# Retention, expert routing and a gated spatial layer on one core: first loads and routing reworked, unread products on TensorE in three waits

## What was changed

**First loads.** SP loads only pair 0's q decay (96 columns) first; its order per pair becomes q, k by width, k by token (five of six chunks), v, and the weight piece of the pair before. ACT starts the other small constants itself: the mask and state decay of the first pair, the first pair's k decay, the identity, then the gate, then the rest; the routing constants come from SP behind pair 1. Each load has its own semaphore. In pair 0, DVE scales one half of q and half of the other, POOL the rest, and DVE scales k. The identity's four copies for the gate are made by ACT, not loaded. The weight splits of pair n are made in pair n+1; those of the last pair by ACT in its last two steps and by DVE in routing.

**Turned rows** use two banks of the accumulator memory in turn.

**Routing.** The token number goes into `r_lanehot`; the operands of the 24 products change places, so slots come out on partitions, and the copy, the transpose and POOL's product go. POOL makes 5 of the 24, DVE 19. The slot table is copied before the other tables; the lists are copied after the first tile's split. PE turns the first tile straight from the gathered rows. Some routing scratch moves to other places, so that gathers may start while it is in use.

**Batch 0 of the last stage.** POOL waits for fewer stores (`early_stores`: the tiles of experts 0 to 6 and those of expert 7 that hold rows of batch 0), and POOL scales these rows.

**Unread products.** `keep_busy` issues 128x128x128 f32 products into a bank that nobody reads: 12 of zeros before the first scores, then of the identity in routing (10, 1, 3, 15, 3), before the first tile's turn (16) and before its product (5).

The diff, cut to its core:

```diff
-        turn_ps = ps[0:C, 5, 0:P + G]
+        turn_ps = [ps[0:C, 5, 0:P + G], ps[0:C, 7, 0:P + G]]
...
@@ sync
-            sp.dma_start(consts[:, 0:DECAYS - P], consts_dram[:, P:DECAYS]).then_inc(decays_in, 16)
+            sp.dma_start(consts[:, 0:C], consts_dram[:, P:P + C]).then_inc(q_decay_in, 16)
+            for n, (i, half, hp) in enumerate(PAIRS):
+                u = hp % 2
+                if n >= 2:
+                    sp.wait_ge(q_scaled, 2 * (n - 1))
+                ...
+                sp.dma_start(q_in[:, u, :], ...).then_inc(q_here[u], 16)
+                sp.wait_ge(out_ready, n * NC + NC)
+                sp.dma_start(k_in[:, hp, :], ...).then_inc(k_here[hp], 16)
+                sp.wait_ge(k_scaled, n + 1)
+                sp.dma_start(kn_in[:, u, 0:NC - 1, :], ...).then_inc(kn_here[u], 16)
+                sp.dma_start(v_in[:, hp, :, :], ...).then_inc(v_here[hp], 16)
+                if n == 1:
+                    sp.dma_start(consts[:, DECAYS - P:NCONST - P], consts_dram[:, DECAYS:NCONST]).then_inc(consts_in, 16)
+                if n:
+                    weights_in(*PAIRS[n - 1])
+            weights_in(*PAIRS[-1])
@@ gpsimd
+                        if n == 0:
+                            nc.gpsimd.tensor_tensor(
+                                q_blocks[0:DH, 0, 0, 0:S // 2]..., q_in[0:DH, 0, 0:S // 2]..., q_decay..., ALU.mult).then_inc(q_scaled, 2)
+                            pool.wait_ge(k_decay_in, 16)
+                            continue
...
-            nc.gpsimd.tensor_tensor(r_tiletok[:, :, :], r_tilehot[:, :, :], ..., ALU.mult).then_inc(tile_tok, 1)
+            pool.wait_ge(slots_split, 1)
+            for t in ON_POOL:
+                nc.gpsimd.tensor_scalar(r_lanehot[:, t, :], cc("lane_no", C), r_lane[:, t:t + 1], cc("token_no", C)[:, t:t + 1],
+                                        ALU.is_equal, ALU.mult).then_inc(lane_hot_rest, 1)
...
-            live = pool.value_load(live_stores[0:1, 0:1], min_val=16 * E, max_val=16 * TILES)
-            pool.wait_ge(y_stored, live)
+            early = pool.value_load(early_stores[0:1, 0:1], min_val=16 * E, max_val=16 * TILES)
+            pool.wait_ge(y_stored, early)
             hold(pool)
             gather(0)
+            for j in range(NJ):
+                R = ROWS[j]
+                pool.wait_ge(y_here[j], 16)
+                nc.gpsimd.tensor_scalar(y_in[0:R, j, :], y_in[0:R, j, :], prob_of[0:R, j, 0:1], None,
+                                        ALU.mult).then_inc(y_scaled_done, 1)
@@ tensor
+            def keep_busy(bank, operand, count):
+                for _ in range(count):
+                    nc.tensor.matmul(ps[:, bank, 0:P], operand, operand)
+
+            pe.wait_ge(state_zero, 1)
+            keep_busy(7, state[:, :, :].rearrange("p a d -> p (a d)"), 12)
...
-                pe.wait_ge(rows_copied, n * NC + c + 1)
+                if n or c:
+                    pe.wait_ge(rows_copied, n * NC + c)
...
+            keep_busy(6, ident[:, :], 10)
             pe.wait_ge(routed_code, 1)
...
+            keep_busy(6, ident[:, :], 15)
+            pe.wait_ge(slots_split, 1)
             nc.tensor.transpose(ps[0:NT, 6, 0:C], r_pos[:, :], ident[0:C, 0:C])
+            keep_busy(7, ident[:, :], 3)
+            pe.wait_ge(tile_hot, 1)
...
-                mm = nc.tensor.matmul(ps[0:TILE_COLS, 2, 0:P], r_tiletok[:, t, :], r_lanehot[:, t, :],
+                mm = nc.tensor.matmul(ps[:, 2, 0:TILE_COLS], r_lanehot[:, t, :], r_tilehot[:, t, :],
                                       start=t == 0, stop=t == NT - 1)
             mm.then_inc(pe_step, 1)
-            pe.wait_ge(routed_code, 5)
-            nc.tensor.transpose(ps[:, 3, 0:TILE_COLS], r_slots[:, :], ident[0:TILE_COLS, 0:TILE_COLS]).then_inc(pe_step, 1)
...
+            keep_busy(7, ident[:, :], 16)
             turn_x(0, True)
+            pe.wait_ge(tables_done, 1)
+            keep_busy(7, ident[:, :], 5)
             live_end = pe.value_load(expert_end[0:1, E - 1:E], min_val=1, max_val=TILES + 1)
             first_product(0)
+            pe.wait_ge(probs_done, 1)
+            nc.tensor.transpose(ps[0:NT, 6, C:2 * C], r_prob[:, :], ident[0:C, 0:C]).then_inc(pe_step, 1)
             turn_x(1)
@@ scalar
+            act.dma_start(consts[:, K_END - P:FIRST_END - P], ...).then_inc(inside_in, 16)
+            act.dma_start(consts[:, Q_END - P:Q_END], ...).then_inc(k_decay_in, 16)
+            act.dma_start(ident[:, :], consts_dram[:, 0:P]).then_inc(ident_in, 16)
...
+                if c < 2 and n:
+                    weights_hi(n - 1, c)
+                if c >= NC - 2 and n == NPAIRS - 1:
+                    weights_hi(n, c - (NC - 2))
@@ vector
+            nc.vector.tensor_tensor(q_blocks[DH:P, 0, 1, :]..., q_in[DH:P, 0, :]..., ...).then_inc(first_q, 1)
+            nc.vector.tensor_tensor(q_blocks[0:DH, 0, 0, S // 2:S]..., q_in[0:DH, 0, S // 2:S]..., ...).then_inc(first_q, 1)
+            nc.vector.tensor_tensor(k_dec[:, 0, :, :], kn_in[:, 0, 0:NC - 1, :], ...).then_inc(first_k, 1)
...
+            for part in range(2):
+                weights_lo(NPAIRS - 1, part)
             end = r_end[:, 1:1 + E]
+            dve.wait_ge(pe_step, 7)
+            V.tensor_copy(slot_token[:, :], ps[:, 2, 0:TILES]).then_inc(tables_ready, 1)
...
-            x_to(0, True)
             xt_lo_of(0)
             x_to(1)
+            dve.wait_ge(pe_step, 8)
+            V.tensor_copy(lists_sb[:, :, :].rearrange("t a p -> t (a p)"), ps[0:NT, 6, 0:2 * C]).then_inc(lists_ready, 1)
```

More of the change, by code:

```diff
@@ L191, in build @@
     r_experti = scratch("experti", [C, NT], I32)
-    r_before = scratch("before", [C, 1 + NT * E + NT])
     r_need = scratch("need", [C, E], I32)
     r_tiles = scratch("tiles", [C, E], I32)
-    r_end = scratch("end", [C, 1 + E])
     r_base = scratch("base", [C, E])
@@ L204, in build @@
     r_lanehot = scratch("lanehot", [C, NT, P], F32R)
-    r_tilehot = scratch("tilehot", [C, NT, TILE_COLS])
-    r_tiletok = scratch("tiletok", [C, NT, TILE_COLS], F32R)
-    r_slots = scratch("slots", [TILE_COLS, P])
-    NT_DVE = NT - NT // 6
+    r_tilehot = scratch("tilehot", [C, NT, TILE_COLS], F32R)
+    ON_POOL = range(0, NT, 5)
+    cursor[0] = rest + 4 * TILES * D
+    r_before = scratch("before", [C, 1 + NT * E + NT])
+    r_end = scratch("end", [C, 1 + E])
     r_done = scratch("done", [1, TILES, E])
@@ L218, in build @@
     r_sel = scratch("sel", [C, NT])
+    r_end_of_all = cursor[0]
     cursor[0] = rest
@@ L547, in _ @@
                     pool.sem_inc(x_gathered, 1)
+            pool.wait_ge(tables_done, 1)
+            hold(pool)
             with pool.Fori(2, E) as e:
@@ L752, in turn_x @@
             def turn_x(t, first=False):
-                pe.wait_ge(x_here, t + 1)
-                if not first:
+                if first:
+                    pe.wait_ge(x_gather[0], 16)
+                else:
+                    pe.wait_ge(x_here, t)
                     pe.wait_ge(xt_lo_done, t)
                 for k in range(KD):
-                    mm = nc.tensor.transpose(ps[:, 4, k * P:(k + 1) * P], x_cur[:, k * P:(k + 1) * P], ident[:, :])
+                    x = xg[:, 0, k * P:(k + 1) * P] if first else x_cur[:, k * P:(k + 1) * P]
+                    mm = nc.tensor.transpose(ps[:, 4, k * P:(k + 1) * P], x, ident[:, :])
                 mm.then_inc(xt_ready, 1)
@@ L1151, in _ @@
                     update_state(i, b2, hp, c)
-                if c in (2, 4):
-                    weights_lo(i, b2, hp, c // 2 - 1)
+                if c in (2, 4) and m > NC:
+                    weights_lo(pair(i, b2, hp) - 1, c // 2 - 1)
                 if c == 3 and m > NC:
```

226 lines of the change are left out of this document (139 added, 87 removed).

## The computation

```
scores = scale * q @ k^T                    # (4, 8, 576, 576)
ret = (scores * Dmat) @ v                   # Dmat = gamma^(i-j) for i >= j, else 0
```

```
e = fresh_e if s == 0 or local_gate[b, s] < 0.5 else prev_e
out[b, s] = p[e] * (relu(x[b, s] @ w1[e]) @ w2[e])
```

## The kernel as it stood

| | us |
|---|---|
| median of 3 runs | 699.59 |
| all runs | 697.4, 699.59, 703.6 |
| the profiled execution, its time | 700.63 |
| the profiled execution, its span | 698.9 |

### One profiled run, no edit

The page is one execution under the profiler, slowest core; times in us unless marked ns, Lnnn a source line. Parts: engine busy times, 40 slices in busy tenths (PEclk is TensorE's granted clock), DMA queues, the critical chain, the costliest instruction groups (busy, mean ns, idle before and its releaser), DMA issues.

```text
span 698.9 us, 13226 instructions
## 1 busy us (share of the span) xinstructions
PE 656.7 (94%) x4228; PEld 543.9 (78%) x4229; DVE 284.4 (41%) x606; ACT 219.2 (31%) x510; POOL 363.1 (52%) x226
## 2 busy tenths in 40 slices
PE   3999999935999999999999999969999999999997
PEld 2777777624788888888888888757998998998996
DVE  2566666682323322332433322335365075057041
ACT  1455555500221222222122221244434334144212
POOL 3654565225559999999999997757020011000000
PEclk9999999955999999999999999989999999999999
DMA  9999999206844434434343433332011002100102
GB/s 260 301 272 254 259 271 252 58 18 208 303 123 135 151 135 133 150 129 137 131 146 134 150 135 105 98 120 78 2 44 70 16 21 79 46 1 0 61 1 76
DMA packets 60432, 88.46 MB, mean 127 GB/s; under 512 B 5272, under 2 KB 33592, under 8 KB 60280
## 3 DMA queue, kind: packets, MB, share of 16 engines
q1 hardware_dynamic: 41976, 64.40, 30.8%
q0 software_dynamic: 3472, 11.28, 5.4%
q10 hardware_dynamic: 14944, 12.24, 5.4%
HBM read 71.89 MB, written 17.84 MB: 128 GB/s over the span
## 4 chain that ended last, share of the span: by engine, by line
PE 91%; DVE 3%; DMA 2%; issue 1%; ACT 1%; POOL 1%; SPq 0%; ACTq 0%; DVEq 0%; POOLq 0%
PE ps L742 32%; PE ps L732 24%; PE ps L674 6%; PE ps L633 5%; PE ps L644 3%; PE ps L776 3%; PE ps L739 2%; PE ps L730 2%; PE ps L662 2%; PE ps L743 2%; PE ps L733 2%; PE ps L657 2%; PE ps L757 2%; PE ps L828 1%; PE ps L910 1%
## 5 line engine op out<-in xcount | busy, mean ns | idle before, releaser
L562 POOL TENSOR_TENSOR w_lo<-stage,w_hi 128x1024 f32 x48 | 115.5, 2407 | 8.0 <-POOL w_hi L560 8.0
L560 POOL TENSOR_TENSOR w_hi<-stage,zero 128x1024 f32 x48 | 92.6, 1929 | 6.4 <-issue 6.4
L732 PE MATMUL ps<-w_lo,w_hi 128*128 128x512 f32 (+1 forms) x260 | 89.7, 345 | 0.0
L516 POOL TENSOR_TENSOR q_blocks<-q_in,consts_sb 64x576 f32<-64x576 f32 x32 | 44.8, 1401 | 56.8 <-PE ps L662 45.1
L742 PE MATMUL ps<-w_lo,xt_hi 128*128 x184 | 73.3, 398 | 0.0
L742 PE MATMUL ps<-w_lo,ht_hi 128*128 x184 | 72.6, 394 | 0.0
L1281 DVE TENSOR_TENSOR xt_lo<-ps,xt_hi 128x512 fp32r<-128x512 f32 x25 | 17.3, 692 | 126.7 <-ACT xt_hi L987 126.7
L732 PE MATMUL ps<-w_hi,w_lo 128*128 128x512 f32 (+1 forms) x195 | 67.4, 345 | 0.0
L732 PE MATMUL ps<-w_hi 128*128 128x512 f32 (+1 forms) x195 | 67.2, 345 | 0.0
L1000 ACT CAST ht_hi<-ps 128x512 fp32r<-128x512 f32 x50 | 26.9, 591 | 124.2 <-PE ps L776 124.2
L742 PE MATMUL ps<-w_hi,ht_hi 128*128 x161 | 63.2, 393 | 0.0
(11 more groups left out here) (188 smaller groups left out, 1485.8 us busy)
## 6 DMA issues: line engine op xcount, KB each, us to landing
stage<-in_w SPq DMA_DIRECT2D x64, 512.0 KB, 3.7
y_slots<-y_sb ACTq DMA_DIRECT2D x25, 256.0 KB, 2.3
q_in<-in_q_t SPq DMA_DIRECT2D x16, 288.0 KB, 3.7
kn_in<-in_k_n SPq DMA_DIRECT2D x16, 288.0 KB, 5.2
k_in<-in_k_t SPq DMA_DIRECT2D x16, 288.0 KB, 5.2
v_in<-in_v_n SPq DMA_DIRECT2D x16, 288.0 KB, 6.7
x_rows<-x_sb ACTq DMA_DIRECT2D x16, 288.0 KB, 5.1
out<-out_sb SPq DMA_DIRECT2D x16, 256.0 KB, 2.0
```

What stands on the lines that cost most here:

```text
L516: nc.gpsimd.tensor_tensor(q_blocks[d, u, h, :].rearrange("p (c t) -> p c t", c=NC), q_in[d, u, :].rearrange("p (c t) -> p c t", c=NC), q_d ...
L560: nc.gpsimd.tensor_tensor(hi, stage[:, j % HP, :], zero[:, 0:1].broadcast_to([P, PIECE]), ALU.add).then_inc(hi_done, 1)
L562: nc.gpsimd.tensor_tensor(lo, stage[:, j % HP, :], hi.bitcast(F32), ALU.subtract).then_inc(split_done, 1)
L732: nc.tensor.matmul(to, *p, start=False, stop=False)
```

## On the chip

New time over old: 0.984, so faster.

The changed kernel takes 688.25 us (median of 6, 687.87 to 690.13); the kernel before, on the same chip, 699.75 (697.4 to 703.6). The ratio is 0.984, 95% interval 0.981 to 0.987: 11.5 us faster, where 16.9 were forecast. The profiled execution took 690.13 (span 688.4), 10.5 less than that of before. The experiments ran in three groups, each on one chip, where the kernel before took 700.41, 700.26 and 699.77 in the median. Its rows answer to those ahead of the prediction.

A forecast was written before the change was run, and what follows sets the result against it. PE, busy 94% of the span, bounds the kernel; time can be won only where it waits or runs at half clock. 6.9 + 6.0 + 4.0 = 16.9 off 700.63 gives 683.7 us, range 679 to 692.

The forecast's parts named there:

- First loads: forecast 6.9: Start: earlier loads and shared scaling, with the clock up, bring the fifth chunk at 15.35 instead of 22.23, 6.9 us earlier.
- the 9.7 from the bytes of both queues: Start: if both load queues share bandwidth, v lands after 2020 KB, at 9.7 us; the case taken.
- the 6.4 of SP's bytes first: Start: if SP's queue went first, v lands after 1.18 MB, at 6.4 us; start 1.0 us earlier.
- elsewhere the change adds nothing to PE's path: Outside start, routing and the last stage's wait, PE's path gets nothing added: size 0.
- its q lands near 10.7 ... covered by 1.3: Pair 1 at the start: q lands near 10.7, POOL finishes at 13.5, scores due near 14.8; 1.3 us to spare.
- Routing: forecast 6.0: Routing and first tile: first expert product 3.3 us earlier, the product itself 3.0 shorter, small additions; sum 6.0.
- the 0.20: Routing: without the 1.0 us POOL's product cost, DVE starts a lane mask each 0.20 us, 19 ending at 155.2.
- Fillers cost nothing warm: Routing waits: identity products cost nothing at full clock; 16 take 4.3 of the 5.4 us before the gather lands.
- clock lost among the 24 mask products: Rival in routing: the clock falls there, so routing gains 0.1, total 11.0, time 689.6 us; chance 0.16.
- Tile 5: forecast 0.5 spare: Expert 2's first tile: POOL's fourth weight piece is ready 0.5 us before PE needs it, 3.7 of 4.2 used.
- the rival of a POOL bound: Rival at tile 5: POOL loses 3 to 10 us as fills and loads meet gathers; 687 to 694 us; chance 0.12.
- Tail: forecast 4.0: Last stage: batch 0's gather starts earlier, first product 3.4 us earlier, 4.7 if the clock stays up; 4.0 taken.

The follow-up runs named there:

- the repeat: The changed kernel, unedited, profiled once more: 693.45 us.
- the one with six products: The changed kernel with 6 instead of 16 identity products between the mask products and the first tile's turn: 687.2 us.
- the combined kernel: Changed kernel with buffers at before's addresses, second-pair q awaiting only its decays, routing constants three pairs later, extra identity products before and among mask products: 685.5 us.
- the second experiment: The changed kernel with its two added small buffers folded into others' slack, so later buffers lie at before's addresses: 685.0 us, ratio to before 0.980.
- the padded kernel: The kernel before with 128 unused bytes ahead of the buffers that follow the routing tables: 702.55 us against 700.26, ratio 1.0029.

## Review

### Why the prediction was right, and by which steps it was not

The time lay in the range (679 to 692), 4.6 above the point, and the direction was right. Step by step, on the profiled pair:

**First loads: forecast 6.9, measured 7.0 at the fifth chunk.** v landed at 9.56 (2.62 and 6.94 for its transfer), near the 9.7 from the bytes of both queues and far from the 6.4 of SP's bytes first. Here the trace agrees with the rule that the prediction cites from the Trainium skill, page "DMA: Bandwidth & Descriptors", section "Queues, rings and completion order", in so far as v had to share. The sum was right in part by luck: it put all 868 KB of ScalarE's queue ahead of v, and 624 KB of these landed behind it, at 10.5 to 13.4, while other loads took their place. Of the 7.0, 5.7 was left at the last state product (131.81, before 137.54). The pause of 1.2 us near 38 us, ScalarE waiting for a store of x, took most of the rest. So "elsewhere the change adds nothing to PE's path" failed. Of the 11 other traces of the changed start six have one such pause of 0.4 to 1.3 on PE, near 38 or 39, 54 or 61 us, and five have none. The step "its q lands near 10.7 ... covered by 1.3" failed: POOL waited not for q (landed at 10.35) but for the rest of the decays, until 11.8, and PE waited 0.3 to 1.7 for its scores in all seven traces with this wait and the zero products. In two of them (the repeat and the one with six products) the clock then fell near 16.

**Routing: forecast 6.0, measured 4.1.** Three terms of it were mis-sized. DVE's 19 masks end, counted from attention's last state product, not 1.2 earlier than before but 0.3 (18.64 for 18.91; 0.6 in most other traces): one of two operations starts every 0.27, and the 0.20 was that of one operation. POOL's take 0.85, not 0.67. So the gather starts 1.6 earlier and not 2.3. "Fillers cost nothing warm" failed with the clock: the 16 took 6.28 and held the turn back by 1.3. These two, 0.7 and 1.3, make the shortfall. The product itself gained as forecast: 24 passes in 5.7 instead of 8.5. So the rival "clock lost among the 24 mask products" did come true: the clock fell at 149.3, and among these products too in the six other traces with this layout of the fillers. PE was busy for 1.24 of the 2.0 us from 145 on, and for 0.9 of each of the next two. Whether the thin products did it or the wait in front of them is not separated. Its price of 5.9 was too high, since the clock rose again at 156.1 under the 16 products. The Trainium skill's page "TensorE: Matmul & The Clock Gate", section "A second HAM failure mode: psum-queue depth-cycling", names small idles between groups of matmuls as the cause of such swings in another kernel. This trace agrees in that PE had such idles before each fall. With the gaps between the mask products filled (the combined kernel) the clock stayed up in two traces of four, and in the other two it fell right behind the waits in front of them, which all four have.

**Tile 5: forecast 0.5 spare, measured 1.53.** The difference is luck: both sides came late. POOL's fourth piece was 6.4 earlier than before and not 9.2 (the gathers alone took 2.0 longer), and tile 5 was 9.1 earlier and not 12.9. In the other variants 0.2 to 3.6 are left, and in one of them PE had to wait 1.6 for the piece: there the rival of a POOL bound came true.

**Tail: forecast 4.0, measured 4.7**: 3.0 to the first x4 product (forecast 3.4), 0.3 in the dead tiles, 1.3 because the clock stayed up. The last is luck in part. Of the ten traces with the early wait and POOL's scaling, three lost the clock in the tail (at 455.2, 456.1 and 459.7), and from the first x4 product on these took 2.1, 2.35 and 0.45 us more than the changed kernel did.

**What was missing: minus 4.0.** From the second tile to the dead one the changed kernel takes 275.87, the one before 271.90. The prediction had no term for the diff's few lines on small buffers, and no row of before could have priced them. The addresses are that term, as the second experiment and the padded kernel before show. Sum: 5.7 + 4.1 - 4.0 + 4.7 = 10.5, the difference of the two profiled executions. With the addresses put back the median is 685.0, 1.3 from the forecast. In that kernel's trace start, routing and tail bring 6.9, 4.6 and 4.2, where 6.9, 6.0 and 4.0 were forecast, so what is left of the miss lies in routing.

### What to carry to other kernels

In a loop that a single engine bounds, compare the loop's period before and after, even if the diff doesn't touch the loop: a small buffer added in front of its operands can take back over a quarter of the gain (4.0 of 14.5 here), and a trace shows it as a longer pass without any wait. When a stage is pulled forward, ask what it still waits for that isn't pulled forward with it, such as a store that must free a buffer. Two edits can be worth 3 us together of which one alone brings little and the other costs, so a prediction has to ask of each wait that goes which engine can take up the work at that moment, and what stands ahead of that work in the engine's list. Products that keep TensorE's clock up pay where they end before the work they bridge. Placed among thin products they are a bet: in two traces of four the clock fell all the same, and then the products took nearly twice their time.

### What the runs showed of the hardware, unexpectedly

- A pass of 512 columns with a 128x128 weight load takes 0.2276, 0.2293, 0.2324 or 0.2334 us, with the turned tile and its neighbours at an offset of 384, 320, 256 or 448 modulo 512 bytes. The weights' own addresses were the same in all.
- A DVE comparison of 96x128 takes 0.273 us and starts every 0.20; with a product by a second scalar 0.336 and every 0.26 to 0.31. On POOL the two take 0.64 and 0.85, the first one of a row up to 1.56.
- Between executions of the combined kernel nearly all spread goes with TensorE's granted clock. Six runs: mean clock 1.000, 1.000, 0.998, 0.996, 0.993, 0.988 with spans of 682.5, 683.7, 683.7, 683.2, 687.3, 690.6 us.
- In the repeat of the changed kernel a wait of 1.5 us near 15 us was followed by ten at half clock; with the addresses put back a wait of 1.2 us at the same place was not.
- A store of 288 KB (rows of x) took 11.1 us to land while the loads of the first pairs ran, and 3.3 us when issued at 43.5.
